# Weight loads in pieces, splits spread over the last head, and a reordered start in an attention and projection kernel

## What was changed

w_in is loaded in four pieces, one at each of the last four heads, and g with a semaphore of its own at the step after; w_out comes in four pieces. VectorE splits w_in in four single steps between the low parts of the last head (parts 6 to 9), where there were two pairs; low_x of tile 1 goes ahead of find_z of tile 0. TensorE does the first half of tile 0's projection inside the last head and the second half, with the turn of tile 1, at the start of the step after. At the start of the program VectorE's constant fills go ahead of its work on the first queries, TensorE multiplies the identity 48 times before its first work, 16 times after the first queries are turned and 3 times after each score for a maximum in head 0, GpSimd splits the keys of head 1 only after the first queries are split, and VectorE places the second third of the first queries, which ScalarE did.

```diff
@@ sync, in load(n)
+                if isinstance(n.i, int) and HEADS - UH <= n.j < HEADS:
+                    t = n.j - (HEADS - UH)
+                    sp.dma_start(w_in_raw[:, t, :], w_in[t * P:(t + 1) * P, :]).then_inc(w_loaded, 16)
+                if isinstance(n.i, int) and n.j == HEADS:
+                    sp.dma_start(g_sb[:, :], g_ln.rearrange("(t p) -> p t", p=P),
+                                 allow_slow_non_contiguous=True).then_inc(g_loaded, 16)
...
-            sp.dma_start(w_in_raw[:, :, :], w_in.rearrange("(t p) f -> p t f", p=P)).then_inc(w_loaded, 16)
-            sp.dma_start(g_sb[:, :], g_ln.rearrange("(t p) -> p t", p=P),
-                         allow_slow_non_contiguous=True).then_inc(w_loaded, 16)
             sp.wait_ge(scored, KT * HEADS)
-            sp.dma_start(w_out_raw[:, :, :], w_out.rearrange("(t p) n -> p t n", p=P)).then_inc(wo_loaded, 16)
+            for c in range(KF // 2):
+                sp.dma_start(w_out_raw[:, 2 * c:2 * c + 2, :],
+                             w_out.rearrange("(t p) n -> p t n", p=P)[:, 2 * c:2 * c + 2, :]).then_inc(wo_loaded[c], 16)
@@ gpsimd, split_k(m) and step(n)
+                if m.j == 1 and isinstance(m.i, int):
+                    pool.wait_ge(q_split, 1)
...
                 low_part(n - 1, 1)
-                begin_projections(n, 1)
                 low_part(n - 1, 2)
                 low_part(n - 1, 3)
                 begin_projections(n + 1, 0)
+                begin_projections(n + 1, 1)
                 begin_projections(n, 2)
@@ scalar, place_q(m, c)
+                if c == 1 and first_pair(m):
+                    return
@@ scalar, after attention
-            act.wait_ge(wo_loaded, 16)
+            act.wait_ge(g_loaded, 16)
             for t in range(KF):
+                if t % 2 == 0:
+                    act.wait_ge(wo_loaded[t // 2], 16)
@@ vector, start: the seven memsets moved ahead of the first queries; then
+            dve.wait_ge(q_turned, 2)
+            dve.wait_ge(q_placed, 1)
+            nc.vector.tensor_copy(queries_of_first(qT_low, slice(0, D)), turned_first(slice(0, D)))
+            nc.vector.tensor_copy(queries_of_first(qT_high, slice(0, D)), turned_first(slice(D, P)))
+            nc.vector.tensor_copy(queries_of_first(qT_high, slice(D, P)),
+                                  turned_first(slice(D, P))).then_inc(q_placed, 1)
@@ vector, begin_projections and step(n)
+            def split_w(t):
+                if t == 0:
+                    dve.wait_ge(w_loaded, 16 * KD)
                     dve.wait_ge(k_turned, NCH * HEADS)
                     dve.wait_ge(q_turned, NCH * HEADS // 2)
+                raw = w_in_raw[:, t, :]
+                nc.vector.tensor_copy(wi_high[:, t, :], raw).then_inc(w_high_done, 1)
+                dve.wait_ge(w_high_done, t + 1)
+                nc.vector.tensor_tensor(wi_low[:, t, :], raw, wi_high[:, t, :].bitcast(fp32),
+                                        ALU.subtract).then_inc(wi_ready, 1)
...
+                if part in (6, 7, 8, 9) and last_head(n):
+                    split_w(part - 6)
...
             def step(n):
-                begin_projections(n, 3)
-                begin_projections(n, 5)
-                begin_projections(n, 4)
                 low_part(n, 2)
+                begin_projections(n, 7)
...
                 low_part(n, 4)
+                begin_projections(n, 8)
...
-                begin_projections(n, 1)
                 begin_projections(n, 2)
...
                 low_part(n, 6)
+                begin_projections(n, 9)
...
                 low_part(n, 8)
+                begin_projections(n, 3)
+                begin_projections(n, 4)
+                begin_projections(n, 5)
                 normalize(n - 1)
-                begin_projections(n + 1, 0)
...
                 low_part(n + 1, 0)
+                begin_projections(n + 1, 6)
@@ tensor
+            def keep_warm(count):
+                for _ in range(count):
+                    nc.tensor.matmul(pv_ps[:, 0:P], ident_r[:, :], ident_r[:, :], start=True, stop=True)
+            keep_warm(48)
...                                                        in turn_q
+                if first_pair(m) and c == NCH - 1:
+                    keep_warm(16)
...                                                        in score_for_max
+                if first_pair(m):
+                    keep_warm(3)
...
             def step(n):
+                begin_projections(n - 1, 2)
+                begin_projections(n, 3)
                 turn_k(n + 1, 2)
...
-                begin_projections(n - 1, 1)
-                begin_projections(n, 3)
                 score(n, 3)
-                begin_projections(n - 1, 2)
...
                 score(n, 13)
                 begin_projections(n + 1, 0)
                 score_for_max(n + 2, 2)
+                begin_projections(n, 1)
                 weigh_values(n - 1, 9)
```

More of the change, by code:

```diff
@@ L170, in build @@
         w_loaded = sem("w_loaded")
-        wo_loaded = sem("wo_loaded")
+        g_loaded = sem("g_loaded")
+        wo_loaded = [sem(f"wo_loaded{c}") for c in range(KF // 2)]
         consts = sem("consts")
@@ L663, in _ @@
         def _(dve):
+            nc.vector.memset(qT_low[HALF:P, :, :].bitcast(fp32), SHIFT_PART)
+            for part in (p_high, p_low):
+                nc.vector.memset(part[:, :, KT * SQ:KT * SQ + HALF], 0.0)
+            nc.vector.memset(averaging[:, :], 1.0 / P)
+            nc.vector.memset(v_parts[:, :, :, VW - 1:VW], 1.0)
+            nc.vector.memset(chunk_max[:, :, :, :], 0.0)
+            nc.vector.memset(kT_one[HALF:P, :, :].bitcast(fp32), 1.0).then_inc(fills, 1)
+            dve.wait_ge(fills, 1)
             dve.wait_ge(q_loaded[0], 16)
@@ L672, in _, with queries_of_first, turned_first @@
                                     ALU.subtract).then_inc(q_split, 1)
[L674 to L681, removed]
+            def queries_of_first(buffer, rows):
+                return buffer[rows, 0:2, CH * HALF:2 * CH * HALF].rearrange("p h (t c) -> p h t c", c=HALF)
+            def turned_first(rows):
+                return st_ps[0][rows, 0, 0:CW].rearrange("p (t h c) -> p h t c", h=2, c=HALF)
+            dve.wait_ge(q_turned, 2)
[4 more added lines that the diff above has]
+                                  turned_first(slice(D, P))).then_inc(q_placed, 1)
             def reduce_scores(m, o):
@@ L789, in low_x, with begin_projections @@
                                         ALU.subtract).then_inc(x_low_done, 1)
-            def begin_projections(n, part):
-                if part in (0, 1) and last_head(n):
-                    dve.wait_ge(w_loaded, 32)
+            def split_w(t):
+                if t == 0:
+                    dve.wait_ge(w_loaded, 16 * KD)
                     dve.wait_ge(k_turned, NCH * HEADS)
                     dve.wait_ge(q_turned, NCH * HEADS // 2)
[L798 to L803, removed]
+                raw = w_in_raw[:, t, :]
[3 more added lines that the diff above has]
+                                        ALU.subtract).then_inc(wi_ready, 1)
+            def begin_projections(n, part):
+                if part in (6, 7, 8, 9) and last_head(n):
+                    split_w(part - 6)
                 if part == 2 and last_head(n):
```

## The computation

```python
# q, k, v: (4, 8, 1152, 64); w_in: (512, 1024); w_out: (1024, 512)
q_pool = q.reshape(B, H, S // 2, 2, D).mean(axis=3)
scores = 1 / sqrt(D) * (q_pool @ k.transpose(0, 1, 3, 2))
attn = softmax(scores)                      # sum + 1e-9
x = (attn @ v).transpose(0, 2, 1, 3).reshape(2304, 512)
h = x @ w_in
solu = h * softmax(h)
ln = (solu - mean(solu)) / sqrt(var(solu) + 1e-6) * g_ln
out = ln @ w_out
```

## Where the time went without the edit

| | |
|---|---|
| time, median of 3 runs | 769.22 us (768.75 to 769.4) |
| profiled execution, its own time | 768.24 us |
| its span | 766.4 us |
| TensorE matmul busy | 706.2 us (92%) |
| VectorE busy | 580.6 us (76%) |
| ScalarE busy | 507.5 us (66%) |
| GpSimd busy | 370.1 us (48%) |
| reduction for the maxima (L690), mean | 549 ns |
| w_in load, 2048 KB | 1 issue |

### One profiled run, no edit

The page is one execution under the profiler, slowest core; times in us unless marked ns, Lnnn a source line. Parts: engine busy times, 40 slices in busy tenths (PEclk is TensorE's granted clock), DMA queues, the critical chain, the costliest instruction groups (busy, mean ns, idle before and its releaser), DMA issues.

```text
span 766.4 us, 21230 instructions
## 1 busy us (share of the span) xinstructions
PE 706.2 (92%) x7496; PEld 598.1 (78%) x7496; DVE 580.6 (76%) x1106; ACT 507.5 (66%) x924; POOL 370.1 (48%) x343
## 2 busy tenths in 40 slices
PE   2999999999999999999999999957899999999996
PEld 1578888888888878888888888846688888888884
DVE  5688988988989889889888898846755556565552
ACT  3499889899898988998989989845232322222421
POOL 2576866767758667677586675531101010100000
PEclk9999999999999999999999999979999999999998
DMA  4342343224323432233234213133011010101011
GB/s 154 93 111 64 87 113 83 80 65 113 100 62 94 104 80 77 71 108 99 62 97 115 65 31 71 27 111 111 3 25 27 15 27 14 27 14 28 14 28 28
DMA packets 41797, 51.68 MB, mean 67 GB/s; under 512 B 24672, under 2 KB 24672, under 8 KB 41760
## 3 DMA queue, kind: packets, MB, share of 16 engines
q1 hardware_dynamic: 41760, 51.18, 25.4%
HBM read 32.51 MB, written 4.72 MB: 49 GB/s over the span
## 4 chain that ended last, share of the span: by engine, by line
PE 61%; ACT 13%; DVE 12%; issue 11%; DMA 2%; SPq 1%; ACTq 0%; DVEq 0%; POOL 0%; POOLq 0%
PE h_ps L1002 13%; PE y_ps L1124 12%; PE st_ps L947 8%; PE smax_ps L923 7%; PE st_ps L948 5%; PE pv_ps L970 4%; PE pv_ps L972 4%; PE pv_ps L971 4%; DVE chunk_max L690 3%; ACT p_high L534 3%; DVE p_low L717 3%; ACT qT_low L520 2%; ACT p_pool L554 2%; PE zt_ps L1104 2%; ACT qT_high L524 2%
## 5 line engine op out<-in xcount | busy, mean ns | idle before, releaser
L690 DVE TENSOR_REDUCE chunk_max<-smax_ps 128x1 f32<-128x384 f32 (+1 forms) x480 | 248.0, 549 | 26.6 <-PE smax_ps L923 19.4
L430 POOL TENSOR_TENSOR p_low<-p_pool,p_high 128x576 f16<-128x576 f32 x128 | 164.6, 1291 | 132.4 <-ACT p_pool L554 132.4
L534 ACT ACTIVATE p_high<-st_ps 128x576 f16<-128x576 f32 x288 | 188.1, 653 | 56.6 <-PE st_ps L948 54.6
L947 PE MATMUL st_ps<-qT_high,kT_both 128*128 128x288 f32 x576 | 184.1, 333 | 19.7 <-DVE p_low L717 17.5
L923 PE MATMUL smax_ps<-kT_both,qT_high 128*128 128x384 f32 (+1 forms) x480 | 169.5, 384 | 2.8 <-DVE chunk_max L690 2.1
L948 PE MATMUL st_ps<-qT_low,kT_one 128*128 128x288 f32 x576 | 163.5, 297 | 0.0
L970 PE MATMUL pv_ps<-v_parts,p_high 128*128 128x65 f16 x1440 | 159.3, 194 | 4.2 <-DVE x_all L751 4.2
L971 PE MATMUL pv_ps<-v_parts,p_high 128*128 128x64 f16 x1440 | 157.2, 193 | 0.0
L972 PE MATMUL pv_ps<-v_parts,p_low 128*128 128x65 f16 x1440 | 156.3, 194 | 0.0
L970 PEld LDWEIGHTS pv_ps<-v_parts,p_high 128*128 128x128 f16 x1440 | 130.0, 98 | 29.9 <-issue 12.7
L947 PEld LDWEIGHTS st_ps<-qT_high,kT_both 128*128 128x128 f32 x576 | 109.5, 190 | 42.5 <-DVE p_low L717 30.7
(11 more groups left out here) (86 smaller groups left out, 1237.4 us busy)
## 6 DMA issues: line engine op xcount, KB each, us to landing
k_raw<-in_k SPq DMA_DIRECT2D x32, 288.0 KB, 3.4
q_raw<-in_q SPq DMA_DIRECT2D x16, 576.0 KB, 4.4
v_raw<-in_v SPq DMA_DIRECT2D x32, 288.0 KB, 3.3
kT_one<-kT_both SPq DMA_DIRECT2D x32, 288.0 KB, 4.2
out<-y_sb SPq DMA_DIRECT2D x36, 128.0 KB, 2.3
qT_high<-qT_high SPq DMA_DIRECT2D x15, 288.0 KB, 3.1
qT_low<-neg_max SPq DMA_DIRECT2D x128, 0.5 KB, 2.0
w_in_raw<-in_w_in SPq DMA_DIRECT2D x1, 2048.0 KB, 7.9
```

The source lines that it names most:

```text
L430: nc.gpsimd.tensor_tensor(weights_of(p_low, r, t), p_pool[:, s, :], weights_of(p_high, r, t), ALU.subtract).then_inc(pool_low, 1)
L534: nc.scalar.activation(weights_of(p_high, r, t).rearrange("p (g c) -> p g c", g=2), scores_of(n, t), ACT.Exp, scale=SM_SCALE)
L690: nc.vector.reduce_max(chunk_max[0:rows, m.j % 2, j, c:c + 1], smax_ps[(NCH * QT * m.j + o) % 2][0:rows, 0:CW], AX.X).then_inc(smax_reduce ...
L947: nc.tensor.matmul(bank, kT_both[:, r, keys], qT_high[:, s, queries], start=True, stop=False)
```

## On the chip

New time over old: 1.041, so slower.

The changed kernel took 800.99 us (797.38 to 801.7) against 768.99 us, a ratio of 1.041 with a 95% interval of 1.038 to 1.044: 32 us slower. The profiled execution has a span of 799.6 us, 33.2 us over the kernel before.

A forecast was written before the change was run, and what follows sets the result against it. TensorE was taken as busy 92% of the span, with gains only where it waits, at head 0's fill and the join. 769.2 - 11 (join) - 5.5 (start) = 752.7 us; predicted 752.5, range 746 to 760.

The forecast's parts named there:

- Its way to a slower time: Head 0 and join: low clock adds 4.8 us, fourth-split wait takes back 11 us; about 772 us, slower chance 0.02.
- 5.5 us earlier forecast: Start, head 0: query copies moved to VectorE, less fill cost, plus a raised clock; about 5.5 us less.
- the 45 others: Head 0: 45 extra products of about 0.11 us, adding 4.8 us if the clock stays low.
- the 1 us that the forecast had for the reordered fills and copies: Head 0: three query copies moved to VectorE take 1.5 us off; fills cost q_sum perhaps 0.5 us.
- The 4 to 5 us for the clock: Head 0: identity products raise the clock; about 3 us off over 15 chunks, 1 to 2 us in first scores.
- 11 us forecast: Join between last head and projections: about 11 us less in all.
- 7 and 3 us for the first two: Join: earlier weight load takes about 7 us off, xT_low of tile 1 before the z chain about 3 us.
- about 4 us for late scores behind the splits: Last head: scores 14 to 17 come some 4 us late, partly given back by the earlier second projection.
- 2 to 3 us for the w_out split: Join: the w_out split may hold tile 0's last product for 2 to 3 us.
- 2 for the clock: Join: about 2 us off for matmuls that ran at the low clock after the long stop (0.24 against 0.13 us).
- wait for the fourth split: Last head: first projection waits for VectorE's fourth split, whose subtraction alone takes 1.2 us.

## Looking back

### Why the prediction of a faster kernel was wrong

**The main cause.** The kernel became 32 us slower (800.99 against 768.99 us) because the 109 identity products put ahead of TensorE's head loop moved that loop, by 217 instructions, within the blocks in which its instructions are fetched. From its new place the loop no longer keeps its code: each of the five jumps back to its start stops TensorE for about 3.5 us (17.0 us in all) while instructions are fetched, 70 packets of them in the whole program instead of 24, and a stretch at the low clock follows. The loop from head 4 to head 27 took 385.3 us instead of 351.3, with the same 4,608 products. Moving it on by 39 instructions that do nothing, to 256 later than before, which is about one block, took the loop to 351.5 us and the kernel to 773.95 us, although its program grew longer. Moving the loop of the unchanged kernel by 64 such instructions made that kernel take 791.7 us, with the same five stops. The two together show that the place decides, and neither the number of instructions nor the products: later by 217 or by 64 instructions the loop is fetched in every turn, later by 256 it is not.

**Why a small move does it.** The loop is 1,756 TensorE instructions in the built program (a product counts as two, with its weight load), and in stretches that run straight on about 260 of them, by the trace, pass between two packets of 16,384 bytes; so the loop covers seven or eight blocks, by where it begins. In the kernel before it is fetched in the first turn and never again; in the changed one nine packets come in every turn. That seven fit and eight do not, with one fetched ahead, is argued from these counts and not measured. The Trainium skill, "Runtime: NRT & Kernel Launch", section "Instruction fetch mechanics", says that TensorE holds 128 KiB of instructions, filled in blocks of 16 KiB or 256 instructions, and that a taken branch to a block outside the current two-block window must fetch it before it goes on. The packet size agrees, and so does a packet in each of the five stops; the 128 KiB no run here shows. The two-block window does not agree: the kernel before jumps back over about seven blocks five times without a fetch.

**The step that failed: the loop was left out of the sum.** The prediction looked at the two places where TensorE waits, the start and the join, and gave the loop between them no term, since none of its instructions changes. Its way to a slower time was a low clock at the start and the join (772 us): the clock did stay low at the start, but that way had nothing of the loop either. The 34.0 us lie there.

**The start: 5.5 us earlier forecast, 7.4 us later measured.** The forecast gave no time to the 48 identity products ahead of the queries and the 16 behind them, and had them raise the clock. The 48 took 10.5 us, 0.22 us each, twice the 0.11 us at which the forecast priced the 45 others; TensorE turned the first queries at 12.4 us instead of 9.5, and 16 more (3.4 us) stood ahead of the keys. The clock did not rise sooner but later: it came to its high level at about 44 us, against 35 us before. Without the products head 0 ended 2.4 us earlier than before, and the products alone cost 9.8 us. Those 2.4 us are more than the 1 us that the forecast had for the reordered fills and copies (1.5 less 0.5), because VectorE's work on the first queries also became shorter, 0.77 instead of 1.63 and 1.81 us for two of its three operations. GpSimd's second key split, which ran at the same time before, now waits for it; that this is the reason was not tried alone. The 4 to 5 us for the clock did not come at all; they were also counted high, since 15 scores shortened from 0.70 to VectorE's 0.55 us give 2.3 us and not 3.

**The join: 11 us forecast, 8.0 us measured.** The mechanism held, and its main terms in size. The kernel without the products, whose join gives 8.1 us, shows them in TensorE's waits over the whole join. Those for VectorE's low parts fell from 9.8 to 3.7 us: the 7.7 us stop behind the weight load is gone, and a stop of 2.3 us behind the new splits came. The 4.0 us for xT_low are gone, and 2.6 us for zT_low came, since VectorE's eight w_out subtractions (5.3 us) stand ahead of it. That is 6.1 + 4.0 - 2.6 = 7.5 us. The forecast had 7 and 3 us for the first two, about 4 us for late scores behind the splits, and 2 to 3 us for the w_out split. What failed here is its sum: 12 us off (7, 3 and 2 for the clock) less 2 to 3 us leaves 9 to 10 us even if all of the 4 us come back, and 5 to 6 us if none do, and so never 11. Little came of those 2 us for the clock: TensorE was busy in the join for 70.6 us instead of 71.1. Before, the first 12 products of a projection, behind the xT_low stop, took 4.6 us at the low clock; now 12 behind the new stops take 4.95 us, against 2.8 us for such a group at the high one. The first projection waited 1.8 us, against 2.3 us before. The forecast had it wait for the fourth split, but that ended 2.4 us after its first product; the xT_low that it needs stands behind the third split and ended 0.1 us before.

**What the change is worth otherwise.** Without its products, and with the loop at its old place, it took 760.07 us, 1.2% less than before. Of the 8.1 us of the join and the 2.4 us of the start, 2.6 us are lost again behind the join, at the low clock: 1.4 us in the first output tile, which follows the stop for zT_low (13.8 instead of 12.4 us, granted clock 0.89 instead of 1.00), and 1.3 us in the last (8.2 instead of 6.9 us, 0.63 instead of 0.75). Why the last tile differs was not tried.

### What to carry to other kernels

Instructions added ahead of a long loop can change that loop, even if they fall into idle time: count the loop's instructions, and look after every edit at the instruction queue's packets and at the first instruction after each jump back. When a stretch with equal work and equal counts gets longer, compare its granted clock and its "issue" waits before looking for a new dependency; padding that does nothing, put into the slow kernel and into the fast one, is a cheap test. And price filler work by a row of the same kind of product on the same engine: here it cost 9.8 us, where 4 to 5 us were to be won.

### What the runs showed of the hardware that was not expected

- A jump back over 1,756 TensorE instructions cost no stop in one place and 3.5 us (17.0 us in five) in another, and with the low clock behind it 34 us in the changed kernel, 24 us in the kernel before with 64 instructions more ahead.
- Fetches in code that runs straight on hide: before, twelve packets between 41 and 147 us, and TensorE's waits from 60 to 490 us have no "issue" in them.
- 39 wait instructions that were already satisfied took 4.3 us, 0.11 us each.
- TensorE's clock did not rise through 64 identity products in a row, apart from one group of turns, nor through the 45 among the scores: it rose at about 44 us, the last of them ending at 33.5 us. The Trainium skill, "TensorE: Matmul & The Clock Gate", part 1, says that activity releases the low clock; in this case the release came 9 us later with more products. The profile's clock row reads 9 in those slices, so there the durations had to be read instead.
